# Folded rows of w1 as four 64 by 64 quarter tiles, behind the full chunks

### What does this kernel compute?

```python
N, D, E, F = (1536, 320, 8, 1024)
for e in range(E):
    for k in range(2):
        mask = top2[:, k] == e
        h = np.maximum(x[mask] @ w1[e], 0.0)          # w1[e]: 320 x 1024
        out[mask] += top2_w[mask, k, None] * (h @ w2[e])
```

### Which lines change?

The eight folded matmuls of a block (64 rows by 128 columns) become sixteen (64 rows by 64 columns, each writing 64 of the 128 PSUM partitions) and come after the full chunks. The bank is opened by its first full chunk. `b_hidden` is still raised once for each bank, now by the last folded matmul of each (f = 3, c = 1, r = 0 and 1), where it had been the last full chunk.

```diff
                 pe.wait_ge(b_relu, 2 * (b - 1) + 2 + R)
-                for f in range(4):
-                    for r in range(2):
-                        rows = slice(64 * r, 64 * r + 64)
-                        pe.matmul(ps_a[:, r, f * P:(f + 1) * P], w1_now[rows, u, 2 * F + f * P:2 * F + (f + 1) * P],
-                                  xT[rows, 2], start=(f == 0), stop=False, skip_group_check=True)
                 for f in range(FT):
                     for k in range(2):
-                        last = pe.matmul(ps_a[:, f // 4, (f % 4) * P:(f % 4 + 1) * P],
-                                         w1_now[:, u, k * F + f * P:k * F + (f + 1) * P], xT[:, k],
-                                         start=False, stop=(k == 1), skip_group_check=True)
-                    if f % 4 == 3:
-                        last.then_inc(b_hidden, 1)
+                        pe.matmul(ps_a[:, f // 4, (f % 4) * P:(f % 4 + 1) * P],
+                                  w1_now[:, u, k * F + f * P:k * F + (f + 1) * P], xT[:, k],
+                                  start=(f % 4 == 0 and k == 0), stop=False, skip_group_check=True)
+                for f in range(4):
+                    for c in range(2):
+                        at_f = 2 * F + f * P + 64 * c
+                        for r in range(2):
+                            rows = slice(64 * r, 64 * r + 64)
+                            last = pe.matmul(ps_a[64 * c:64 * c + 64, r, f * P:(f + 1) * P],
+                                             w1_now[rows, u, at_f:at_f + 64], xT[rows, 2],
+                                             start=False, stop=True, skip_group_check=True)
+                            if f == 3 and c == 1:
+                                last.then_inc(b_hidden, 1)
```

### What did one profiled run look like?

One profiled execution on the slowest core, in us unless ns is written; L12 is line 12 of the kernel. 1 busy time (PEld: TensorE's weight loads), 2 busy tenths in 40 slices (PEclk: granted clock), 3 DMA queues, 4 the chain that ended last, 5 costly groups with the idle time before them and its releaser, 6 DMA issues.

```text
span 562.8 us, 9938 instructions
## 1 busy us (share of the span) xinstructions
PE 517.9 (92%) x3477; PEld 405.5 (72%) x3478; DVE 175.0 (31%) x453; ACT 134.1 (24%) x285; POOL 103.3 (18%) x133
## 2 busy tenths in 40 slices
PE   8498994589797999999999999999998899999996
PEld 7497994577686888888878787878776465565654
DVE  3455665611000101010101010010103666666653
ACT  4276541011110212121212121211111223333232
POOL 2266740211000101010101011010004212313000
PEclk9889997599988999999999999999999999999999
DMA  7776725389997463636363646454302111111000
GB/s 214 233 225 223 229 92 158 100 293 359 360 332 264 127 222 120 230 120 225 121 220 129 214 135 207 142 196 153 106 24 82 36 47 47 58 35 50 31 24 24
DMA packets 40353, 87.39 MB, mean 155 GB/s; under 512 B 4748, under 2 KB 21292, under 8 KB 40204
## 3 DMA queue, kind: packets, MB, share of 16 engines
q1 hardware_dynamic: 32284, 70.99, 38.2%
q0 software_dynamic: 2640, 9.01, 5.0%
q10 hardware_dynamic: 5408, 7.12, 4.0%
HBM read 78.05 MB, written 9.06 MB: 155 GB/s over the span
## 4 chain that ended last, share of the span: by engine, by line
PE 66%; DMA 10%; DVE 2%; issue 2%; SPq 1%; POOL 1%; ACT 0%; POOLq 0%; ACTq 0%; DVEq 0%
PE ps_y L1148 20%; PE ps_a L1134 18%; PE ps_y L1191 8%; DMA w_sb<-w 7%; PE ps_a L1130 5%; PE ps_a L1182 4%; PE ps_lr L1182 3%; DMA w_now<-w 2%; PE ps_t L1111 2%; PE ps_b L1200 2%; PE ps_a L1179 1%; PE ps_lr L961 1%; PE ps_lr L1179 1%; DMA yab<-y_dram,slot_idx 1%; SPq L329 1%
## 5 line engine op out<-in xcount | busy, mean ns | idle before, releaser
L1148 PE MATMUL ps_y<-w_sb,hiddenT 128*128 x496 | 138.7, 433 | 0.7 <-issue 0.7
L1134 PE MATMUL ps_a<-xT,w_now 128*128 128x128 f32 x992 | 120.9, 281 | 0.0
L1134 PEld LDWEIGHTS ps_a<-xT,w_now 128*128 128x128 f32 x992 | 115.0, 194 | 4.0 <-issue 0.4
L1148 PEld LDWEIGHTS ps_y<-w_sb,hiddenT 128*128 128x128 f32 x496 | 91.8, 190 | 35.5 <-issue 1.2
L861 DVE COPY xT<-ps_t 64x128 f32<-64x128 f32 x86 | 24.3, 282 | 266.9 <-PE ps_t L1111 266.3
L486 POOL DMA_INDIRECT xg<-x_dram,token_idx x31 | 29.5, 952 | 251.1 <-PE ps_t L1111 248.3
L595 ACT ACTIVATE hiddenT<-ps_a 128x512 f32<-128x512 f32 x62 | 37.0, 597 | 145.8 <-PE ps_a L1134 145.8
L1191 PE MATMUL ps_y<-wout_sb,hT 128*128 128x320 f32 x192 | 53.9, 434 | 1.9 <-DVE hT L918 1.9
L1130 PEld LDWEIGHTS ps_a<-xT,w_now 64*128 64x128 f32 x496 | 31.1, 192 | 23.8 <-issue 22.4
L1191 PEld LDWEIGHTS ps_y<-wout_sb,hT 128*128 128x128 f32 x192 | 35.6, 190 | 16.1 <-DVE hT L918 2.4
L1130 PE MATMUL ps_a<-xT,w_now 64*128 64x128 f32 x496 | 37.2, 291 | 10.2 <-DMA w_now<-w 7.8
(11 more groups left out here) (191 smaller groups left out, 467.4 us busy)
## 6 DMA issues: line engine op xcount, KB each, us to landing
w_now<-w SPq DMA_DIRECT2D x31, 1024.0 KB, 4.9
w_sb<-w SPq DMA_DIRECT2D x8, 1280.0 KB, 11.9
w_now<-w SPq DMA_DIRECT2D x62, 128.0 KB, 5.5
mb_sb<-m_dram SPq DMA_DIRECT2D x10, 512.0 KB, 5.6
y_dram<-y_sb ACTq DMA_DIRECT2D x31, 160.0 KB, 2.4
kvo_sb<-kvo SPq DMA_DIRECT2D x12, 324.0 KB
qk_sb<-qk SPq DMA_DIRECT2D x24, 160.0 KB
x_dram<-x_sb SPq DMA_DIRECT2D x12, 160.0 KB, 4.3
```

The source lines that it names most:

```text
L1134: last = pe.matmul(ps_a[:, f // 4, (f % 4) * P:(f % 4 + 1) * P], w1_now[:, u, k * F + f * P:k * F + (f + 1) * P], xT[:, k], start=False, s ...
L1148: last = pe.matmul(ps_y[:, 0:DM], hiddenT[:, u, k], w.rearrange("p o n -> p (o n)"), start=(k == 0), stop=(k == FT - 1))
```

### How long did it take before?

| | |
|---|---|
| median of 3 runs | 567.77 us |
| profiled execution | 564.54 us, span 562.8 us |
| TensorE matmul busy | 517.9 us (92%) |
| TensorE weight load busy | 405.5 us (72%) |
| ScalarE, VectorE busy | 134.1 us (24%), 175.0 us (31%) |
| mean granted TensorE clock | 0.97 |
| full chunks, L1134: busy | 120.9 us in 992 matmul records |
| folded rows, L1130: busy | 37.2 us in 496 matmul records |
| second layer, L1148: busy | 138.7 us in 496 matmul records |

### Faster or slower?

The edit cost 0.81% of the run time.

The changed kernel took 572.81 us (median of five runs, 567.91 to 574.46) against 567.91 us for the kernel before beside it (567.28 to 569.47): ratio 1.0081, 95% interval 1.0045 to 1.0117, so it is slower by 0.8%. A second set on another occasion gave 573.28 us against 567.64 us, ratio 1.0129 (1.0086 to 1.0172); before it ran, 1.005 to 1.009 and a block period of 9.67 us were expected, and the period was 9.67 us again.

The account below looks back on a forecast made before the run. TensorE was taken to bound the expert blocks; the folded piece stays 1.09 us (8 x 0.118 + 0.15), with small terms of 1.5 us in all and 0.6 us once. Forecast 568.2 us, range 564.5 to 576.

Parts of the forecast that it names:

- its small terms: Folded piece: step stretch and change-over savings within 0.05 us a block, 1.5 us in all; behind block 0, 0.6 us once.
- its slow case: Folded piece: if only two tiles ever run together, 2.04 us, 29 us more, 597 us; slower in all had 0.27.
- All four quarters run together, so the folded piece stays 1.09 us: Folded piece: four 64 by 64 tiles run side by side, 8 x 0.118 + 0.15 = 1.09 us as before.
- One instruction per 15 ns may stretch a step a little, within 0.05 us a block: Folded piece: twice the instructions, about the state update's pace, may stretch steps; within 0.05 us a block.
- The new place costs little: Behind full chunks: ReLUs end 1.2 us after the piece, under transposes and 4.31 us second layer; block 0 costs 0.6 us.
- The weight load is still awaited whole: First layer of the expert blocks: the wait for the whole weight load remains; no size given.

Follow-up runs that it names:

- the order by rows: Changed kernel with all eight quarter tiles of the upper 64 rows first, then the eight of the lower rows; 577.95 us in one execution.

### Why was the prediction right in its range and wrong in its likeliest case?

The forecast was 568.2 us in a range of 564.5 to 576, with 0.60 for no change beyond 0.5% and 0.27 for slower. The measured 572.81 us lies in the range, on the side that had 0.27. That the range held it owes something to luck: nothing that the forecast named leads to 572.8 us, since its small terms came to 1.5 us and 0.6 us once, and its slow case to 597 us.

**The main cause** is a register read. Between the transposes of a block and its second layer TensorE's sequencer reads the block's expert number. With the sixteen quarter tiles directly in front of the transposes, the second layer begins 0.51 or 0.63 us after the first transpose in place of 0.33. With nothing but this read moved ahead of the first layer, the gap fell to 0.38 us, the block period (from one block's transposes to the next's) from 9.67 to 9.39 us, and the time to 567.49 us, beside 567.13 us for the kernel before. Two more reads at the same place made the changed kernel's period 11.00 us, 0.66 us a read, and that of the kernel before only 10.05 us.

**All four quarters run together, so the folded piece stays 1.09 us:** this was right. It took 1.03 us, four records start within 20 ns, and when the order of the loops let only two tiles start together it took 1.52 us. The strongest slow case, 597 us for only two tiles at a time, was sound in direction; its price was not tested, since in those orders four tiles still overlapped in the middle of the piece, and the kernel took 577 to 578 us in one execution each.

**One instruction per 15 ns may stretch a step a little, within 0.05 us a block:** this is the step that failed. The pace was looked at only as a limit inside the folded piece, where it indeed stretched nothing. Its price was behind the piece: an array that consumes 64 instructions in a microsecond leaves the sequencer too little lead (the time by which it is ahead of the array) for the 0.66 us read that follows. From two more reads in each kernel, the lead is estimated at 1.4 to 1.5 us behind full chunks and 0.4 to 0.5 us behind quarter tiles. The read cost 0.28 us a block (9.67 less 9.39); the folded piece and its new place by themselves saved 0.11 us (9.50 less 9.39), which the sum had at nothing. What was allowed 0.05 us a block came to 0.175 us net on the period, and over some 24 blocks to 4.2 us and not 1.5.

**"The new place costs little"** was right. The old 64 by 128 matmuls behind the full chunks gave a period of 9.46 us against 9.50 and a median of 566.18 us against 567.13. The ReLUs, both released at the end, ended about 1.2 us behind the folded piece, with some 4 us to go before the next first layer.

**"The weight load is still awaited whole"** held too. In some of the first seven blocks the first layer waits for its weights, 4.4 us in all in the changed kernel's profile (`L1129` in its page) against 7.8 us in that of the kernel before:

```profile
L1130 PE MATMUL ps_a<-xT,w_now 64*128 64x128 f32 x496 | 37.2, 291 | 10.2 <-DMA w_now<-w 7.8
```

So these blocks don't add to the sum, and that profile's span grew by only 3.4 us. How much of this the longer block takes up is not settled: the changed kernel's second profile waited 7.0 us, and with the 11.00 us blocks of two more reads there was no such wait at all.

**Not foreseen, and not settled:** from the dummy matmuls behind the last block to the dense block's first transposes 8.76 us passed in the kernel before and 9.2 to 9.7 us in the kernels with quarter tiles, but 8.76 us in the quarter-tile kernel with two more reads. The difference is the last block's store, 1.82 us in the kernel before and 2.77 and 2.37 us in the two profiles of the changed one. Why the store takes longer is open; no run was made for it. It would be 0.6 to 0.9 us of the measured 4.9.

### What carries over to other kernels?

Splitting a matmul into more and shorter ones can be free on the array and still cost time behind it: look at what TensorE's sequencer must do next (register reads, address arithmetic), and put such reads ahead of long matmuls, not behind a burst of short ones. In the profile this shows as an idle weight-load half "<-issue" where loads otherwise run ahead, and as a value that alternates with the halves of an unrolled loop. A gain of 0.1 us a block over 24 blocks is smaller than what executions of one kernel differ by (563.2 to 570.6 us in 35 of the kernel before, at mean granted clocks of 0.970 to 0.957), so judge such a change by the period of a steady block.

### What did the runs show of the hardware?

- One read of a 4-byte value from SBUF into a TensorE register, with what belongs to it, takes 0.66 us when nothing hides it (two more took the gap from 0.57 to 1.89 us).
- Quarter tiles of 64 by 64 in float32 start four at a time and step every 0.11 us, the same as two row tiles (0.11) and close to one full matmul record (3.77 us / 32 = 0.118): 64 loads and matmuls in 1.03 us, 16 ns each.
- In the order by rows, matmuls on the lower tiles start 0.50 us into the piece, before the last six records of the upper tiles, which stand ahead of them in the program: the record that raises `b_hidden` for the upper half is the 22nd of the 32 and not the 16th.
- Behind quarter tiles the weight loads stood idle for 0.17 us, whatever followed; behind pairs of 64 by 128 tiles it was 0.12 us.
- A dip of the granted clock behind waits of 1.49 and 1.11 us cost 1.6 us; the changed kernel had it in one profile and not in another.
- The same 160 KB store took 1.8 us at the end of some kernels and 2.2 to 2.8 us at the end of others; the cause is open.
